# One Trainium2 kernel, its end rewritten: last softmax over several PSUM banks, combine weights in fp32, second layer and output by column halves

### What does this kernel compute?

```python
N, D, E, S_per_e, F = (3072, 384, 8, 4, 1024)      # all fp32
logits = x @ phi                                   # 3072 x 32
d = exp(logits - logits.max(0)); d /= d.sum(0) + 1e-09
slot_input = (d.T @ x).reshape(E, S_per_e, D)
for e in range(E):
    h = np.maximum(slot_input[e] @ w1[e], 0.0)
    slot_out[e] = h @ w2[e]
c = exp(logits - logits.max(1)); c /= c.sum(1) + 1e-09
return (c @ slot_out.reshape(32, D)).astype(np.float32)
```

### Which lines change?

- The last tile's post is written out on its own. The negated outputs `x2` are copied by ScalarE (chunks 0, 2) and VectorE (chunk 1), the transposes go to three banks, and logits, their transposes, maxima and sums each have a bank of their own. The merge's maximum is taken beside the last softmax.
- Five of the six groups of combine weights are transposed in fp32 (`c_all`, four chunks in 128 rows) before the last two y steps, the sixth between the expert groups in the first layer. `c3`, `c3T` and `so3` are gone.
- The first layer of both groups runs back to back; relu and the copies of `h1T` are shared by ScalarE and VectorE.
- The second layer runs by halves of 192 columns. The slot outputs are copied to four row groups (`so_rep`), and the output is 32-row matmuls in fp32, 192 columns wide.
- Each half is stored as it is made: 12 stores of 384 KB, with rows of 768 bytes instead of 1536. One more load of second-layer weights is issued before the last feed-forward.

```diff
-            tile_steps(None, None, NT - 1)       # in all engines
...
+            def chunks_to_rows(m, bank, at):
+                return t.transpose(bank[:, at * P:(at + 1) * P], c_all[:, 4 * m:4 * m + 4, :].rearrange("p c n -> p (c n)"), ident[:, :])
+
+            pe.wait_ge(post_done, NT - 1)
+            for m in range(4):
+                last = chunks_to_rows(m, ab[0], m)
+            last.then_inc(ct_full, 1)
+            for m in range(4, EARLY_CT):
+                last = chunks_to_rows(m, ab[1], m - 4)
+            last.then_inc(ct_full, 1)
+            for f in range(NF - LAG, NF):
+                mlp_down(NT - 1, f)
+
+            pe.wait_ge(g_done, NT * NF)
+            pe.wait_ge(pb_read, (NT - 1) * POST_USES)
+            for c in range(CH):
+                if c == 1:
+                    pe.wait_ge(x2_dve, 1)
+                else:
+                    pe.wait_ge(x2_act, c // 2 + 1)
+                for dk in range(DK):
+                    last = t.transpose(XT[dk][:, c * P:(c + 1) * P], x2[:, c, dk * P:(dk + 1) * P], ident[:, :])
+                    if c == CH - 1:
+                        last.then_inc(xT_full, 1)
...
+            pe.wait_ge(lt_done, 1)
+            t.transpose(yb[1][:, 0:CS], lT[:, :], ident[0:CS, 0:CS]).then_inc(lt_full, 1)
+            pe.wait_ge(max_all, 3)
+            t.matmul(yb[2][0:1, 0:CS], new_max[:, :], ident[0:CS, 0:CS], start=True, stop=True).then_inc(mx_full, 1)
+            pe.wait_ge(mx_row, 2)
+            t.matmul(yb[2][0:CS, 0:1], max_row[:, :, :].rearrange("p c n -> p (c n)"), ones[0:1, 0:1], start=True, stop=True)\
+             .then_inc(gm_full, 1)
+            pe.wait_ge(lE_done, 1)
+            t.transpose(hb[0][:, 0:CS], lE[:, :], ident[0:CS, 0:CS]).then_inc(dt_full, 1)
+            pe.wait_ge(dt_done, 1)
+            for c in range(CH):
+                last = t.matmul(pb[NS * c:NS * (c + 1), 0:DM], dtok[:, c, :], x2[:, c, :], start=True, stop=True)
+            last.then_inc(add_full, 1)
+            pe.wait_ge(merge_done, 1)
+            pe.wait_ge(acc_done, 2)
+            t.matmul(hb[1][0:NS, 0:DM + 1], merge[:, :], acc[:, :], start=True, stop=True).then_inc(si_full, 1)
...
+                if g == 0:
+                    pe.wait_ge(c_last, 1)
+                    pe.wait_ge(ct_read, 2)
+                    chunks_to_rows(EARLY_CT, ab[1], 0).then_inc(ct_full, 1)
...
+            def second_layer(half, g):
+                cols = slice(half * HALF, (half + 1) * HALF)
                 pe.wait_ge(w2_in[g], 64)
...
+                        last = t.matmul(hb[1 - half][32 * j:32 * j + 32, 256 * g:256 * g + HALF], h1T[:, g, f, 32 * j:32 * j + 32],
+                                        w2[g][j][:, f, cols], start=(f == 0), stop=(f == EF // P - 1), skip_group_check=True)
...
+            def outputs(half):
+                cols = slice(half * HALF, (half + 1) * HALF)
+                pe.wait_ge(so_done, half + 1)
+                for pair in range(PAIRS_OUT):
+                    for m in range(2):
+                        for r in range(4):
+                            n = (half * PAIRS_OUT + pair) * 4 + r
+                            if m == 0 and n >= 6:
+                                pe.wait_ge(o_dve if n % 2 else o_act, n // 2 - 2)
+                            rows = slice(32 * r, 32 * r + 32)
+                            last = t.matmul(OB[n % 6][:, 256 * m:256 * m + HALF], cT[rows, 2 * pair + m, :], so_rep[rows, cols],
+                                            start=True, stop=True)
+                            if m == 1:
+                                last.then_inc(o_full, 1)
+
+            second_layer(0, 0)
+            second_layer(0, 1)
+            second_layer(1, 0)
+            slots_out(0)
+            outputs(0)
+            second_layer(1, 1)
+            slots_out(1)
+            outputs(1)
```

More of the change, by code:

```diff
@@ L106 @@
 POST_SLOT = 4
+HALF = DM // 2
+PAIRS_OUT = NT * CH // 8
+EARLY_CT = (NT - 1) * CH // 4
 NCONST = 4 + 3
@@ L216, in build @@
         tail = ExitStack()
-        gather = ExitStack()
-        ob = [sb(f"ob{i}", [P, 4, DM], where=gather) for i in range(NT * CH // 4)]
-        gather.close()
         over_win = [sb(f"over_win{j}", [P, DK * EF], where=tail) for j in range(NSTAGE)]
         over_wout = [sb(f"over_wout{j}", [P, DK * EF], where=tail) for j in range(NSTAGE)]
[L224 to L229, removed]
+        so_rep = sb("so_rep", [P, DM], where=tail)
+        siT = sb("siT", [P, DK, E, 32], where=tail)
+        si = sb("si", [NS, DM], where=tail)
         so4 = sb("so4", [P, 2, DM], where=tail)
+        cT = sb("cT", [P, NT * CH // 4, P], where=tail)
         h1 = sb("h1", [P, 2, EF], where=tail)
+        pick = sb("pick", [P, 2, 4, E, SPE], where=tail)
         h1T = sb("h1T", [P, 2, EF // P, P], where=tail)
[L233 to L236, removed]
+        sb("over_post", [P, POST_SCRATCH - 2 * EF], where=tail)
+        over_att = [sb(f"over_att{j}", [P, DK * EF], where=tail) for j in range(6)]
         tail.close()
@@ L241, in build @@
         w1 = [[HOMES[4 * g + j][:, :].rearrange("p (k n) -> p k n", n=EF) for j in range(4)] for g in range(2)]
-        w2_homes = [HOMES[8:], over_att[4:] + over_att[:3]]
+        w2_homes = [HOMES[8:], over_att[4:] + over_att[:2]]
         w2 = [[w2_homes[g][j][:, :].rearrange("p (f n) -> p f n", n=DM) for j in range(4)] for g in range(2)]
+        ob = [HOMES[4 + n][:, :].rearrange("p (a c n) -> p a c n", a=2, n=DM) for n in range(PAIRS_OUT)]
         hb = [ps(f"hb{i}") for i in range(2)]
@@ L303, in build @@
         w2_in = [sem(f"w2_in{g}") for g in range(2)]
[L304 to L309, removed]
+        ct_full = sem("ct_full")
+        ct_read = sem("ct_read")
+        x2_act = sem("x2_act")
+        x2_dve = sem("x2_dve")
+        xT_full = sem("xT_full")
+        xT_act = sem("xT_act")
+        xT_dve = sem("xT_dve")
+        lg_full = sem("lg_full")
+        lt_done = sem("lt_done")
+        lt_full = sem("lt_full")
+        max_all = sem("max_all")
+        mx_full = sem("mx_full")
+        mx_row = sem("mx_row")
+        gm_full = sem("gm_full")
+        gm_done = sem("gm_done")
+        alpha_done = sem("alpha_done")
+        lE_done = sem("lE_done")
+        dt_full = sem("dt_full")
+        dt_done = sem("dt_done")
+        add_full = sem("add_full")
+        merge_done = sem("merge_done")
+        acc_done = sem("acc_done")
+        si_full = sem("si_full")
+        si_chain = sem("si_chain")
+        si_done = sem("si_done")
+        cleared = sem("cleared")
+        siT_full = sem("siT_full")
+        siT_done = sem("siT_done")
+        cdiff_done = sem("cdiff_done")
+        cexp_done = sem("cexp_done")
+        c_chain = sem("c_chain")
+        c_last = sem("c_last")
+        h_exp_full = sem("h_exp_full")
+        relu_dve = sem("relu_dve")
+        relu_act = sem("relu_act")
+        h1T_full = sem("h1T_full")
+        h1T_dve = sem("h1T_dve")
+        h1T_act = sem("h1T_act")
+        so_full = sem("so_full")
+        so4_done = sem("so4_done")
+        pick_full = sem("pick_full")
+        so_done = sem("so_done")
         o_full = sem("o_full")
@@ L336, in build @@
         block = ctx.enter_context(nc.Block())
[L339 to L344, removed]
+        H1B = [yb[1], yb[2], hb[0], hb[1]]
+        H1T_BANKS = [[ab[0], ab[1]], [yb[0], pb]]
         HI, LO = 0, 1
@@ L427, in _ @@
                 load_w1(0, j)
-            load_w2(1, 0)
+            for j in range(2):
+                load_w2(1, j)
             per = NF // NSTAGE
@@ L436, in _ @@
                 load(1 - n // 2, 2 * (n % 2) + 1)
-            sp.wait_ge(t_full, 3)
-            for j in range(1, 4):
+            sp.wait_ge(h_exp_full, 2)
+            for j in range(2, 4):
                 load_w2(1, j)
[L441 to L446, removed]
+            for half in range(2):
+                cols = slice(half * HALF, (half + 1) * HALF)
+                for n in range(PAIRS_OUT):
+                    sp.wait_ge(o_act, 2 * (half * PAIRS_OUT + n + 1))
+                    sp.wait_ge(o_dve, 2 * (half * PAIRS_OUT + n + 1))
+                    for m in range(2):
+                        sp.dma_start(out_d[2 * n + m][:, :, cols], ob[n][:, m, :, cols]).then_inc(stored, 16)
+            sp.wait_ge(stored, 16 * 4 * PAIRS_OUT)
         @block.gpsimd
@@ L630, in _ @@
             tile_steps(None, NT - 1, NT - 2)
-            tile_steps(None, None, NT - 1)
[L634 to L643, removed]
@@ L644, in _ @@
-            for n in range(NT * CH):
-                m, c = divmod(n, 4)
-                if n % 2 == 0:
+            act.wait_ge(ct_full, 1)
+            a.copy(cT[:, 0:4, :], ab[0][:, :].rearrange("p (m n) -> p m n", n=P)).then_inc(ct_read, 1)
+            act.wait_ge(ct_full, 2)
+            a.copy(cT[:, 4:EARLY_CT, :], ab[1][:, 0:(EARLY_CT - 4) * P].rearrange("p (m n) -> p m n", n=P)).then_inc(ct_read, 1)
+            act.wait_ge(y_step, NT * NF)
```

(165 more changed lines are left out.)

51 lines of the change are left out of this document (24 added, 27 removed).

### What did one profiled run look like?

The page is one execution under the profiler, slowest core; times in us unless marked ns, Lnnn a source line. Parts: engine busy times, 40 slices in busy tenths (PEclk is TensorE's granted clock), DMA queues, the critical chain, the costliest instruction groups (busy, mean ns, idle before and its releaser), DMA issues.

```text
span 723.5 us, 12474 instructions
## 1 busy us (share of the span) xinstructions
PE 603.3 (83%) x4549; PEld 527.8 (73%) x4549; DVE 508.8 (70%) x1297; ACT 320.6 (44%) x693; POOL 221.0 (31%) x193
## 2 busy tenths in 40 slices
PE   0534799979998999899989998899979899985892
PEld 0423788969887888788878888788879889972242
DVE  5793889488949794889578967987698854542413
ACT  1522344544464536453644474446534546452012
POOL 4451233244224332432242423342334223220000
PEclk9965999999999999999999999999999999996897
DMA  9941304310422041214021313112310019863336
GB/s 294 341 152 43 110 3 153 103 53 2 154 80 74 2 153 29 87 40 154 8 98 50 101 55 103 50 57 99 105 49 18 2 44 415 343 213 136 128 134 262
DMA packets 44295, 81.39 MB, mean 112 GB/s; under 512 B 4160, under 2 KB 26816, under 8 KB 44224
## 3 DMA queue, kind: packets, MB, share of 16 engines
q1 hardware_dynamic: 44224, 80.48, 32.4%
HBM read 71.02 MB, written 4.72 MB: 105 GB/s over the span
## 4 chain that ended last, share of the span: by engine, by line
PE 58%; DVE 23%; ACT 8%; issue 6%; POOL 2%; DMA 1%; SPq 1%; DVEq 0%; ACTq 0%; POOLq 0%
PE yb L773 20%; PE hb L760 18%; DVE zs L942 4%; PE ab L686 4%; PE ab L705 3%; PE ab L711 3%; DVE ang L1090 3%; DVE r_end L978 2%; DVE ang L1098 2%; DVE A L989 2%; PE ab L724 2%; PE pb L783 2%; PE yb L887 1%; DVE tmp L956 1%; ACT turns L572 1%
## 5 line engine op out<-in xcount | busy, mean ns | idle before, releaser
L489 POOL TENSOR_TENSOR g_lo<-ang,g_hi 128x384 fp32r<-128x384 f32 x128 | 129.4, 1011 | 403.0 <-DVE g_hi L1103 403.0
L760 PE MATMUL hb<-x_hi,win 128*128 128x384 f32 x768 | 219.5, 340 | 26.3 <-DVE ang L1098 19.6
L773 PE MATMUL yb<-wout,g_hi 128*128 128x384 f32 x768 | 206.1, 349 | 2.4 <-POOL g_lo L489 2.4
L760 PEld LDWEIGHTS hb<-x_hi,win 128*128 128x128 f32 x768 | 141.6, 189 | 33.8 <-DVE ang L1098 26.6
L773 PEld LDWEIGHTS yb<-wout,g_hi 128*128 128x128 f32 x768 | 133.3, 189 | 14.1 <-issue 7.2
L578 ACT ACTIVATE ang<-ang 128x384 f32<-128x384 f32 x128 | 67.2, 525 | 164.7 <-DVE ang L1090 164.6
L773 PE MATMUL yb<-wout,g_lo 128*128 128x384 f32 x384 | 129.2, 336 | 0.0
L760 PE MATMUL hb<-x_lo,win 128*128 128x384 f32 x384 | 129.1, 336 | 0.0
L572 ACT ACTIVATE turns<-hb 128x384 int32<-128x384 f32 x128 | 62.8, 491 | 117.4 <-PE hb L760 117.4
L1090 DVE SCALAR_TENSOR_TENSOR ang<-turns,hb 128x384 f32<-128x384 int32 x128 | 70.6, 552 | 61.9 <-ACT turns L572 61.2
L1098 DVE SCALAR_TENSOR_TENSOR ang<-ang,hb 128x384 f32<-128x384 f32 x128 | 69.8, 546 | 46.6 <-ACT ang L580 46.6
(11 more groups left out here) (157 smaller groups left out, 684.1 us busy)
## 6 DMA issues: line engine op xcount, KB each, us to landing
over_att<-w_dram SPq DMA_DIRECT2D x8, 1536.0 KB, 12.5
zs<-zs_dram SPq DMA_DIRECT2D x16, 384.0 KB, 3.4
zp<-zp_dram SPq DMA_DIRECT2D x16, 384.0 KB, 3.8
kT<-k_by_channel_dram SPq DMA_DIRECT2D x16, 384.0 KB, 5.0
rT<-r_by_channel_dram SPq DMA_DIRECT2D x16, 384.0 KB, 6.0
over_win<-w_dram SPq DMA_DIRECT2D x4, 1536.0 KB, 8.9
over_wout<-w_dram SPq DMA_DIRECT2D x4, 1536.0 KB, 6.7
r_tok<-r_by_token_dram SPq DMA_DIRECT2D x16, 288.0 KB, 5.1
```

Source lines behind the costliest of these rows:

```text
L489: g.tensor_tensor(g_lo[f % RING][:, :], ang[f % 2][:, :], g_hi[f % RING][:, :].bitcast(F32), ALU.subtract).then_inc(glo_done, 1)
L760: last = t.matmul(hb[f % 2][:, 0:TT], win[:, f, w, k, :], x[:, k, :], start=(n == 0), stop=(n == 3 * DK - 1))
L773: last = t.matmul(yb[c][:, 0:DM], gx[f % RING][:, c * P:(c + 1) * P], wout[:, f, w, :], start=(f == 0 and n == 0), stop=(f == NF - 1 and n ...
```

### How fast was the old version?

| what | us |
|---|---|
| time, median of 3 (lowest, highest) | 724.79 (723.89, 725.16) |
| the profiled execution's own time | 725.35 |
| its span | 723.5 |
| last y step of the feed-forward ends | 653.5 |
| first layer of the experts begins | 671.9 |
| second layer of the experts begins / ends | 688.6 / 702.9 |
| of it, transposes of `c3` between the groups (from 693.9 to 697.6) | 3.7 |
| first output matmul begins | 706.4 |
| last output copy ends | 712.7 |

### What was expected?

It took the last 75 us as bound by a chain of single steps between engines, then TensorE, then stores from about 709 us. Terms 2 - 4.5 - 7 = -9.5 us gave 715.3 us, range 711 to 720.

### Faster or slower?

The kernel now needs 1.3% less time.

The kernel after takes 715.18 us (median of 4, 714.13 to 716.21) against 724.83 us before (median of 4, 723.89 to 725.16) on the same chip: ratio 0.9869, 95% interval 0.9849 to 0.9888. The profiled execution took 714.13 us, with a span of 712.4 us against 723.5 us. It is the quickest of the four, so its span difference, 11.1 us, is larger than that of the medians, 9.65 us.

What follows compares the result with a forecast made beforehand.

Steps and rivals of the forecast that it cites:

- Early transposes: Before the last two y steps: waiting for the previous tile's accumulation and holding back both y steps costs +2 us.
- Last softmax and merge: From feed-forward's end to first layer: fewer x2 copies, banks without hand-over and maximum beside softmax cut 18.4 to about 14, -4.5 us.
- First layer: First layer and transposes, 16.7 us, stay about even, since relu of the second group queues behind the first's copy.
- The end: From the second layer's start to the kernel's end: about 28 us instead of 34.9, -7 us.
- The start of the second half: In the end stretch: first output matmul about 9.8 us after the second layer's start, second half about 8 us later.
- The first stores: In the end stretch: the first half's stores start some 8 us earlier relative to the second layer.
- The way to a slower end: Output stretch: 32-row fp32 matmuls, non-overlapping weight loads and half-rate 768-byte-row stores (12 us more) give about 728 us; slower 0.03.

### Why was the prediction right?

The forecast was 715.3 us and the kernel takes 715.18. The direction and every sign of the sum held; three of its four terms were off, by 2.2, 1.1 and 1.6 us. The stages of the profiled execution sum to -11.1 us against the -9.5 forecast, but that execution was the quickest of four (spans 712.4, 712.8, 714.2 and 714.5 us), and the medians differ by 9.65 us: that the forecast lies within 0.2 us of the median is in part luck. The main cause of the gain is the rewritten last softmax and merge: put alone into the kernel before, it takes it from 724.89 to 717.1 us. The y steps are the last matmuls of the feed-forward, and g_lo is GpSimd's product that the last of them waits for. The stages of seven profiled kernels, in us:

| kernel | start of last g_lo to end of y steps | to first layer | to second layer | to the end |
|---|---|---|---|---|
| before | 2.9 | 18.4 | 16.7 | 34.9 |
| before, its stores split by columns | 2.9 | 17.8 | 16.0 | 35.9 |
| before, new last softmax and merge alone | 2.9 | 11.9 | 16.1 | 35.0 |
| after | 5.0 | 11.7 | 15.6 | 29.5 |
| after, column halves undone | 6.6 | 11.9 | 15.3 | 30.9 |
| after, transposes between the y steps | 3.4 | 11.1 | 16.5 | 29.3 |
| after, both of these edits | 3.4 | 11.6 | 15.8 | 30.9 |

**Early transposes, forecast +2 us, measured +2.1.** That they wait for an accumulation that ends just then, and hold both last y steps behind them, was right: TensorE's idle time before them grew from 1.22 to 2.79 us. Behind the first of these y steps they cost 0.5 us by the trace (3.4 against 2.9), and the kernel takes 712.58 us. In one profile with the transposes ahead the granted clock fell from 1.00 to 0.50 behind this idle time, that is from 2.4 to 1.2 GHz, and the stage took 6.6 us; the forecast had no such risk in it.

**Last softmax and merge, forecast -4.5 us, measured -6.7.** This term was mis-sized; the forecast gives TensorE's clock no part in it, and 1.1 to 1.7 us of it come with the clock. Two rows of the kernel before, from its chain of waits:

```profile
656.02 0.89 PE pb L783 x3
...
659.00 1.53 PE pb L790 x18
```

and its busy times over two stretches (granted clock third from the end):

```profile
655.00:656.00 1.00, 0.36 (x3) 0.13 (x3) 0.00 (x0) 0.48 (x1) 0.00 (x0) 0.99 0.69 166
656.00:657.00 1.00, 0.87 (x3) 0.49 (x3) 0.00 (x0) 0.07 (x1) 0.00 (x0) 0.50 1.01 373
```

Before, the clock falls 2.5 us after the y steps, between the first and the second group of transposes; one such group takes 0.89 us and the logits 1.53. After, these stretches of the kernel after show where it falls:

```profile
660.00:661.00 1.00, 0.40 (x3) 0.38 (x3) 0.53 (x3) 0.50 (x3) 0.00 (x0) 0.97 1.06 399
661.00:662.00 1.00, 0.65 (x4) 0.20 (x6) 0.68 (x4) 0.29 (x1) 0.00 (x0) 0.50 0.66 232
```

It falls 5.3 us after the y steps; all nine transposes fit between 656.31 and 657.28 us, 0.97 us, and the logits take 0.89. The nine transposes took 2.3 us before (0.56 + 0.89 + 0.89), so transposes and logits together are 2.0 us shorter. Not all of that is the clock: at full clock the old order's groups take 0.53 to 0.56 us each, some 1.65 for three, so 0.7 of the 2.0 come from running the nine without a stop, and 1.3 from the clock. Three small matmuls of the maxima and sums behind them took 0.49, 0.49 and 0.41 us at half clock before and take 0.34, 0.32 and 0.32 now, 0.4 us more for the clock: 1.7 us of the 2.2 by which the term was short. That the early transposes keep the clock up is not the reason: with the new softmax alone, and without them, the clock falls 4.9 us after the y steps and the stage takes 11.9 us.

How far the new order itself holds the clock up is less sure, because the moment of the fall varies between executions. The kernel before with only its stores split has the old softmax unchanged, and there the clock fell 4.0 us after the y steps (657.3 - 653.3), in the third group of transposes. Its chain and its busy times:

```profile
657.00 0.64 PE pb L785 x3
```

```profile
657.00:658.00 1.00, 0.62 (x3) 0.28 (x3) 0.00 (x0) 0.34 (x1) 0.00 (x0) 0.64 1.06 402
```

Its nine transposes took 1.7 us (0.56 + 0.53 + 0.64) and its logits 1.53, so against this execution the new order is 1.4 us shorter there, and the clock's whole part is 1.1 us instead of 1.7. In the five profiled kernels with the new softmax the fall came 4.9 to 6.4 us after the y steps. What the traces do show is which work is done by then: in each of those five the logits are done 3.1 us after the y steps, ahead of the fall; in both profiled executions of the old order they are done after 6.4 and 7.1 us, behind it. What the later fall owes to the closer spacing of the steps was not tried apart. On this the Trainium skill, "TensorE: Matmul & The Clock Gate", Part 1, says that the gate is throttled by default and that activity releases it, with 1.2 and 2.4 GHz as its two levels. By that rule denser steps would keep the faster level longer; the traces go that way, 2.5 and 4.0 us in the sparse chain and 4.9 to 6.4 in the dense one, but two executions of the same steps are 1.5 us apart, more than the gap between the two kinds (4.0 to 4.9).

The rest is the structure, as forecast: up to the copy of the logits 7.1 us became 3.1 (the 2.0 us above are in this), with two copies of x2 and x2T side by side and no hand-over of one bank between steps, and from there to the first layer 11.4 became 8.6, with the merge's maximum ahead of the last accumulation and the clearing of siT (0.71 us on the chain before) done by GpSimd at 655.7 us.

**First layer, forecast even, measured -1.1 us.** Relu of the second group does queue behind a copy. Of the 1.1 us, 0.6 is the moment at which the clock came back to full: in the kernel before it came 4.5 us after the layer's start and the first 48 matmuls took 7.6 us; with only the stores split, so with nothing changed up to there, it came after 3.2 us, the matmuls took 7.0 us and the stage 16.0. The kernel with the new softmax alone has the same 7.0 and 16.1 us. The other 0.5 is left for the new order, and the executions vary by more (15.3 to 16.5 us in that order).

**The end, forecast -7 us, measured -5.4.** Removing the c3 transposes from the path and the new combine weights bring about 4.1 us (35.0 to 30.9, both at full width), and the halves bring 1.4 to 1.6 us in the traces, 0.7 and 1.9 us by two pairs of ratios that are not clear of noise. The forecast gave the halves 3.3 us (7 less the 3.7 us of the c3 transposes). The size that was off is the rate: 370 to 400 GB/s for the second half of the stores, read from stores with longer rows. It was 319 GB/s, so 2.36 MB take 7.4 us instead of 6.1 at 385. The start of the second half was priced nearly right: its first output matmul came 18.2 us after the layer's start (701.15 - 682.91) where the forecast has 9.8 + 8 = 17.8, and from there to the end it took 11.3 us instead of 10.2. The first stores do start earlier: their first issue comes 11.7 us after the second layer's start (694.64 - 682.91), against 19.5 before (708.12 - 688.62), 7.8 us. With the halves undone it comes after 15.4 us (699.05 - 683.62), so the halves themselves account for 3.7 us of that. The slower rate and a hole between the two halves, here in the busy times of the kernel after, leave 1.4 us of them:

```profile
702.00:704.00 2.00, 1.65 (x25) 1.05 (x19) 1.58 (x4) 1.46 (x4) 0.00 (x0) 1.00 0.48 169
```

**The way to a slower end did not come.** The forecast named 32-row fp32 matmuls and weight loads that don't overlap, with stores at half the rate. The matmuls do overlap: one output group of eight chunk halves takes about 0.9 us (692.55 to 693.5), though each of its matmuls lasts 0.32 us, and the blocks of the second layer take 2.7 to 2.8 us for half the columns against 5.3 for all. The stores lost a fifth of their rate (397 to 319 GB/s), not half.

### What carries over to other kernels?

When a chain of small steps between engines stands at the end of a kernel, price it at both clock levels and ask which steps are done before the clock falls: here the shortened chain had its transposes and logits done by then, which gave 1.1 to 1.7 us beside the steps that were saved. Work that is put "into a wait" must not itself wait for something that ends later than the wait began; behind the y step that was already free to run, the same five transposes cost 0.5 us instead of 2.1. Stores begun 3.7 us earlier by halves are worth only what their rate and the hole between them leave, here under 2 us.

### What did the runs show of the hardware that was not expected?

The rate of stores depends on more than the length of their rows. Rows of 1536 bytes went at 372 GB/s while the copies ran and at 397 after them in the kernel before, but at 361 to 376 GB/s in the kernel after with the halves undone (704 to 706 and 708 to 710 us); rows of 768 bytes went at 371 GB/s in the kernel before and at 319 in the kernel after. The Trainium skill, "DMA: Bandwidth & Descriptors", Specifications, gives 512 bytes as the least transfer for line rate; by that both row lengths would go at the same rate. The traces don't agree: in either program the shorter rows are slower, by 7% (371 to 397) and 12 to 15% (319 to 361 and 376). The loads of the first weights, whose code the change does not touch, show a difference of programs as well. Busy times from 23 to 28 us, of the kernel before and then of the kernel after, GB/s last:

```profile
23.00:28.00 5.00, 2.32 (x18) 1.81 (x16) 4.45 (x12) 4.72 (x5) 1.42 (x1) 1.00 1.06 400
```

```profile
23.00:28.00 5.00, 2.81 (x20) 2.15 (x18) 4.45 (x13) 4.70 (x5) 0.93 (x1) 1.00 1.05 384
```

The kernel before with its stores split has 401 there, those built with the new softmax 381 to 384. The stores show the same difference where nothing about them was changed: the kernel before with the new last softmax and merge alone has the output code, the rows and the output buffer of before, and moved 359 to 369 GB/s:

```profile
704.00:706.00 2.00, 0.00 (x0) 0.00 (x0) 0.36 (x1) 0.00 (x0) 0.00 (x0) 0.76 1.03 359
708.00:710.00 2.00, 0.00 (x0) 0.00 (x0) 0.00 (x0) 0.00 (x0) 0.00 (x0) 0.50 1.03 369
```

So a lower rate than before comes without shorter rows and without another buffer, and part of the step from 397 to 319 GB/s may be of this kind. Here it did not lengthen the end: from the first store's issue to the end it took 715.3 - 699.8 = 15.5 us against 723.5 - 708.1 = 15.4 in the kernel before, whose DMA share is down at 0.07 and less from 721 us on. What in the program sets the rate stays open.

Two executions have the same wait of 2.8 us of TensorE ahead of the early transposes. In one the granted clock then stood at 0.50 to past 654 us, for some 3 us; in the other, the profiled one of the kernel after, it stayed at 1.00. Why the same wait does either was not found. Nor was it found why the clock fell 2.5 us after the y steps in one execution of the old last softmax and 4.0 us after them in another.
